# Alternating the products of the two layers of the last stage one by one

## The diff under test

The second layer's products are no longer issued as a block. Step f of a group now issues, for each of the nine pairs (k, j), one product of the first layer of block f and then one of the second layer of block f - 2. Both waits, for the first layer's bank and weights and for the second layer's `g_lo`, stand ahead of the 18 products. Steps 0 and 1 have only first-layer products, steps 16 and 17 only second-layer ones; the transposes of the next group stand ahead of step 17, as before. The order in which products add into any one bank is kept.

```diff
-            def out_block(g, f):
-                i, nf = f % 3, g * K2 + f
-                ready(pe, glo_done, nf)
+            def of_three(dst, c, f, x_hi, x_lo, j, first, last):
+                part = ((wm_hi, x_hi), (wm_hi, x_lo), (wm_lo, x_hi))[j]
+                return pe.matmul(dst, part[0][:, f, c], part[1], start=(first and j == 0), stop=(last and j == 2), skip_group_check=True)
+
+            def hidden(f, k, j):
+                return of_three(FP[f % 3], slice(k * P, (k + 1) * P), f, xT_hi[:, k, :], xT_lo[:, k, :], j, k == 0, k == KD - 1)
+
+            def output(f, k, j):
+                return of_three(OP[k], slice(KD * P + k * P, KD * P + (k + 1) * P), f, g_hi[:, f % 3, :], g_lo[:, f % 3, :],
+                                j, f == 0, f == K2 - 1)
+
+            def await_hidden(g, f):
+                nf = g * K2 + f
+                if f == 0:
+                    ready(pe, xlo_done, g * KD + (KD - 1))
+                free(pe, g6_done, nf, depth3(f))
+                ready(pe, wml_done, f)
+
+            def await_output(g, f):
+                ready(pe, glo_done, g * K2 + f)
                 if f == 0:
                     free(pe, oa_done, g, 1)
                     free(pe, ov_done, g, 1)
-                for k in range(KD):
-                    c = slice(KD * P + k * P, KD * P + (k + 1) * P)
-                    ins = three_part(OP[k], wm_hi[:, f, c], wm_lo[:, f, c], g_hi[:, i, :], g_lo[:, i, :],
-                                     f == 0, f == K2 - 1)
-                ins.then_inc(yf_done, 1)
 
             def group(g, ahead):
-                for f in range(K2):
-                    i, nf = f % 3, g * K2 + f
-                    if f == 0:
-                        ready(pe, xlo_done, g * KD + (KD - 1))
-                    free(pe, g6_done, nf, depth3(f))
-                    ready(pe, wml_done, f)
+                for f in range(K2 + 2):
+                    if f == K2 + 1 and ahead:
+                        transpose_group(g + 1)
+                    if f < K2:
+                        await_hidden(g, f)
+                    if f >= 2:
+                        await_output(g, f - 2)
                     for k in range(KD):
-                        c = slice(k * P, (k + 1) * P)
-                        ins = three_part(FP[i], wm_hi[:, f, c], wm_lo[:, f, c], xT_hi[:, k, :], xT_lo[:, k, :],
-                                         k == 0, k == KD - 1)
-                    ins.then_inc(fp_done, 1)
+                        for j in range(3):
+                            if f < K2:
+                                hid = hidden(f, k, j)
+                            if f >= 2:
+                                out = output(f - 2, k, j)
+                    if f < K2:
+                        hid.then_inc(fp_done, 1)
                     if f >= 2:
-                        out_block(g, f - 2)
-                out_block(g, K2 - 2)
-                if ahead:
-                    transpose_group(g + 1)
-                out_block(g, K2 - 1)
+                        out.then_inc(yf_done, 1)
```

## What the kernel has to compute

```python
def _moe2_ref(x, w_in, w_out):
    h = x @ w_in                       # 3072x384 @ 384x2048
    relu6 = np.clip(h + 3.0, 0.0, 6.0)
    g = h * relu6 / 6.0
    return (g @ w_out).astype(np.float32)   # @ 2048x384

def reference(**kwargs):
    ...
    attn_out = _attn_ref(**attn_kwargs)
    ...
    x = _moe_ref(x=x, **moe_kwargs)
    return _moe2_ref(x=x, **moe2_kwargs)
```

## Where the time went without the edit

| | |
|---|---|
| time, median of 3 runs | 752.32 us (751.54 to 753.69) |
| time of the profiled execution | 753.17 us |
| its span | 751.4 us |
| TensorE (PE) busy | 700.8 us, 93% of the span |
| VectorE (DVE), ScalarE (ACT) busy | 415.7 us, 287.6 us |
| the chain that ended last: TensorE's share | 80% |
| of it, the three lines of `three_part` (L1077, L1078, L1079) | 23% each, all stages |

### Profiler output for the unedited kernel

The page is one execution under the profiler, slowest core; times in us unless marked ns, Lnnn a source line. Parts: engine busy times, 40 slices in busy tenths (PEclk is TensorE's granted clock), DMA queues, the critical chain, the costliest instruction groups (busy, mean ns, idle before and its releaser), DMA issues.

```text
span 751.4 us, 13851 instructions
## 1 busy us (share of the span) xinstructions
PE 700.8 (93%) x4999; PEld 605.4 (81%) x4999; DVE 415.7 (55%) x590; ACT 287.6 (38%) x523; POOL 145.0 (19%) x190
## 2 busy tenths in 40 slices
PE   1899898979999999947999999999999999999997
PEld 1777777769999999946888888888888888888885
DVE  5899999974666767644654433433343343334332
ACT  0234242412555555533543333433243333334332
POOL 8344444212444444440000000000000000000000
PEclk9999999995999999987999999999999999999999
DMA  8788887126565555533430200200020010001001
GB/s 339 259 285 306 305 296 274 65 79 260 186 225 210 201 215 211 203 100 123 114 118 1 84 0 0 84 0 0 0 84 0 0 55 29 0 0 43 0 1 42
DMA packets 27789, 90.10 MB, mean 120 GB/s; under 512 B 4306, under 2 KB 13582, under 8 KB 22516
## 3 DMA queue, kind: packets, MB, share of 16 engines
q1 hardware_dynamic: 17232, 74.03, 27.9%
q10 hardware_dynamic: 7524, 9.47, 3.6%
q0 software_dynamic: 3008, 6.28, 2.5%
HBM read 73.26 MB, written 17.32 MB: 121 GB/s over the span
## 4 chain that ended last, share of the span: by engine, by line
PE 80%; DVE 9%; issue 4%; DMA 2%; POOL 2%; ACT 1%; ACTq 1%; POOLq 0%; DVEq 0%; SPq 0%
PE psum L1077 23%; PE psum L1079 23%; PE psum L1078 23%; PE psum L1013 3%; DVE attention L584 2%; DVE attention L603 2%; DVE attention L620 1%; PE psum L1052 1%; PE psum L1115 1%; DVE attention L611 1%; DMA attention<-wg_in_dram 1%; PE psum L962 1%; PE psum L972 1%; PE psum L1025 1%; PE psum L1073 1%
## 5 line engine op out<-in xcount | busy, mean ns | idle before, releaser
L785 DVE SCALAR_TENSOR_TENSOR last<-last,psum 128x512 f32<-128x512 f32 x96 | 66.0, 687 | 158.0 <-ACT last L915 158.0
L915 ACT ACTIVATE last<-psum,three 128x512 f32<-128x512 f32 x96 | 66.2, 689 | 155.5 <-PE psum L1079 155.5
L1077 PE MATMUL psum<-xT_hi,wm_hi 128*128 128x512 f32 x288 | 113.2, 393 | 1.6 <-DVE xT_lo L770 1.6
L1078 PE MATMUL psum<-xT_lo,wm_hi 128*128 128x512 f32 x288 | 112.7, 391 | 0.0
L1079 PE MATMUL psum<-xT_hi,wm_lo 128*128 128x512 f32 x288 | 112.5, 391 | 0.0
L1077 PE MATMUL psum<-g_hi,wm_hi 128*128 128x512 f32 x288 | 112.5, 391 | 0.0
L1079 PE MATMUL psum<-g_hi,wm_lo 128*128 128x512 f32 x288 | 112.2, 389 | 0.0
L1078 PE MATMUL psum<-g_lo,wm_hi 128*128 128x512 f32 x288 | 112.0, 389 | 0.0
L789 DVE TENSOR_TENSOR g_lo<-last,g_hi 128x512 fp32r<-128x512 f32 x96 | 66.5, 693 | 67.3 <-ACT g_hi L918 67.3
L918 ACT CAST g_hi<-last 128x512 fp32r<-128x512 f32 x96 | 59.7, 622 | 74.6 <-DVE last L785 74.6
L1077 PEld LDWEIGHTS psum<-xT_hi,wm_hi 128*128 128x128 f32 x288 | 54.4, 189 | 14.1 <-issue 2.9
(11 more groups left out here) (137 smaller groups left out, 1131.4 us busy)
## 6 DMA issues: line engine op xcount, KB each, us to landing
experts<-w_in_dram SPq DMA_DIRECT2D x17, 1536.0 KB, 6.7
attention<-wrkv_dram SPq DMA_DIRECT2D x24, 1024.0 KB, 7.1
attention<-wrkv_dram SPq DMA_DIRECT2D x24, 260.0 KB, 4.1
last<-wm_in_dram SPq DMA_DIRECT2D x16, 384.0 KB, 3.2
xa_dram<-attention ACTq DMA_DIRECT2D x24, 192.0 KB, 2.6
xb_dram<-attention ACTq DMA_DIRECT2D x24, 192.0 KB, 3.4
last<-xb_dram SPq DMA_DIRECT2D x6, 768.0 KB, 5.3
out_dram<-last SPq DMA_DIRECT2D x6, 768.0 KB, 3.8
```

The source lines that it names most:

```text
L785: nc.vector.scalar_tensor_tensor(out=g6[i], in0=rel[i], scalar=6.0, in1=FP[i], op0=ALU.min, op1=ALU.mult).then_inc(g6_done, 1)
L915: nc.scalar.activation(rel[i], FP[i], ACT.Relu, bias=three[:, 0:1]).then_inc(rel_done, 1)
L1077: pe.matmul(dst, a_hi, b_hi, start=first, stop=False)
L1078: pe.matmul(dst, a_hi, b_lo, start=False, stop=False)
```

## Measured

The kernel now needs 0.91% more time.

| | before | after |
|---|---|---|
| time, median | 752.74 us (751.54 to 753.69, 4 runs) | 759.90 us (758.17 to 760.16, 4 runs) |
| ratio to before, 95% interval | | 1.0091 (1.0070 to 1.0113) |
| time of the profiled execution, span | 753.17 us, 751.4 us | 760.16 us, 758.4 us |
| last stage, start of its first to start of its last product | 345.62 to 746.00: 400.38 us | 343.03 to 752.97: 409.94 us |

The change makes the kernel 7.2 us slower. From the page after: the share of the engines in the chain that ended last, and the groups of the first product of each layer. TensorE had 80% of the chain before and has 75% after; "issue", ScalarE and VectorE have one or two points more each.

A forecast was written before the change was run, and what follows sets the result against it. TensorE was taken to bound the last stage; 752.3 us plus 6.6 us of waits at six group starts and 1.0 us at the end gave 759.9 us, range 756.5 to 762.5, with slower at 0.84.

The forecast's parts named there:

- The pace: Last stage, TensorE: products start 0.23 us apart whether neighbours add to the same bank or not; nothing counted for alternation.
- The way to a faster kernel: Each of 1728 products falls from 0.227 to 0.213 us, up to 23 us back, near 737 us; chance of faster 0.10.
- Group starts: Start of each of 6 groups: TensorE waits about 1.0 us for g, 1.1 with the restart; 6.6 us in all.
- restart: After each group-start wait on TensorE: raises the cost from about 1.0 us to 1.1 us.
- The end: End of the last group, which has no transposes: TensorE waits about 1.0 us once more.
- The middle of a group and the transposes: Mid-group, 18 products (4.08 us) cover 3.2 us; at group ends block 14's second layer and twelve transposes just cover 3.5 us.
- TensorE was said to be busy up to the end of the span: Last stage, from 352 us to the span's end: TensorE busy without a gap except the input wait at the start.
- The sum: Whole kernel: 752.3 us plus 6.6 us at group starts and 1.0 us at the end, 759.9 us.

## Looking back

### Why the prediction was right

The prediction was 759.9 us and slower; measured were 759.90 us, 7.2 us more than before. The direction and the cause were right. The exact hit is chance: 7.6 us were forecast, the timeline gives 8.6, and the medians differ by 7.2.

- Main cause. TensorE, which bounds the last stage, now stands and waits at the start of every group of 512 tokens and once at the end. There the alternated order issues a block's second layer directly behind the nine first-layer products of the next block, about 2.0 us; before, 18 products lay between. ScalarE and VectorE need 3.2 to 3.5 us to make its input, the high and the low part `g_hi` and `g_lo`. When one more block was put in between, with the alternation kept, the kernel took 751.05 us, as before (ratio 0.9997). When the alternation was taken out and the short distance kept, it took 760.40 us (1.0118). With one step of each group put back in blocks, the one in which the waits at the group starts stood, and the wait moved behind its first-layer block, it took 752.27 us (1.0014). That shows the distance as the cause; of the alternation no effect was seen.
- The pace was said not to depend on the neighbour's bank, since steps to the same and to another bank were equal in the trace before, 0.22 to 0.23 us. Right: 0.23 us in the alternated pairs, too. The way to a faster kernel, a hidden delay that only a strict alternation takes away (up to 23 us), did not occur; with the waits gone it would have shown in the 751.05 us.
- Group starts, forecast at 1.0 us of waiting and 0.1 us of restart each, 6.6 us in all. Measured 0.77, four times 1.34, and 1.15 us of waiting, and 0.07 to 0.08 us of restart each: 7.7 us. Two things are missing in the forecast. First, 0.21 to 0.25 us pass from the end of `g_lo` to the start of the product that waits (418.22 to 418.46). Second, it took the chain of four operations from the last group, 3.2 us; in the second to the fifth it takes 3.4 us (414.85 to 418.22), since two of the gaps between the operations are 0.10 and 0.12 us there instead of 0.03 to 0.04. The trace before shows the 3.4 us already, 415.86 to 419.24 in the second group:

```profile
415.86 0.39 PE L1079 MATMUL psum<-xT_hi,wm_lo 128*128 128x512 f32 x1
...
418.55 0.69 DVE L789 TENSOR_TENSOR g_lo<-last,g_hi 128x512 fp32r<-128x512 f32 x1 [0.85 <-ACT g_hi L918]
```

The next tokens are loaded and results stored at that time; whether these transfers stretch the chain was not tried. In the first group the wait is shorter, although the chain takes 3.5 us: the first products of block 1 still start 0.43 us apart, at the lower clock level (granted clock 0.50 from 345.5 to 347.8 us), and cover more.
- The end, forecast at 1.0 us, took 0.77 us and 0.1 us of restart. The pairing puts the last first-layer product one step ahead of the last pair's end, which the forecast left out, and here only 0.06 us pass from the end of `g_lo` to the next product (750.97 to 751.03).
- The middle of a group and the transposes were said to cover the chain. Right: no wait for `g_lo` stands there.
- TensorE was said to be busy up to the end of the span. Its last product starts at 746.00 of 751.4 us, and at 752.97 of 758.4 us after the change; the same 5.4 us of output follow, so nothing hangs on it.
- The sum. The waits come to 8.05 us, and the first step after a wait is 0.30 to 0.34 instead of 0.23 us, seven times, 0.6 us more: 8.6 us against 7.6 forecast. The last stage grew by 9.56 us between the two profiled executions; 0.7 us of that lie in its first 18 products, which have the same order in both kernels and of which four more ran at 0.43 us. But it began 2.6 us earlier (343.03 against 345.62 us), in stages that the change leaves alone; in the three other variants it began at 343.07 to 343.92 us, so the profiled execution of before was the late one. The median difference, 7.2 us with an interval of 5.3 to 8.5 us, is a little below the 8.6 us. Against the 751.41 us that the kernel before took beside the variants, at another time, it would be 8.5 us.

The Trainium skill, "Perfetto Trace Analysis", section "Optimizing Tensor Performance", advises to let independent groups of matmuls rotate through banks so that the evacuation of one overlaps the matmuls of the next. This case bears on the overlap: with three rotating banks the chain of 3.2 to 3.5 us, whose first two operations read the bank, is hidden as long as 18 products (4.1 us) stand between, and costs 0.8 to 1.3 us where nine or ten do. What TensorE waited for was the result of the chain, not a free bank. Rotating product by product inside that adds nothing (0.23 us at either neighbour).

### What to carry to other kernels

When two dependent layers are pipelined by blocks on one engine, count the work between a producer and its consumer at the start, in the middle and at the end of the loop: interleaving two blocks moves the consumer's first product ahead by a block, and the ramps lose first. A wait that is hoisted ahead of an interleaved pair holds up the half that was ready, too; a lag of one block more, where buffers allow it, took the wait away here (751.05 us). Before changing an order for the sake of banks, compare the starts of products at steps to the same and to another bank in the trace.

### What was not expected of the hardware

From the end of `g_lo` to the product that waits for it, 0.21 to 0.25 us pass at the group starts, but 0.06 us at the end of the last group. In the program two more waits, for the output banks, stand behind the one for `g_lo` at a group start and none at the end; whether they make the difference was not tried.

After each of these waits the first step between products took 0.30 to 0.34 instead of 0.23 us (418.46 to 418.77). The prediction had counted 0.1 us for it, and it is not a matter of the wait for `g_lo`: before the change the first step after the transposes is as long, 0.32 us. The step is longer by as much as the weight load (PEld) of the second product is late: that starts 0.07 to 0.11 us after the first product, where in the running stream it starts 0.01 us after. Why it starts late was not tried. Before the change:

```profile
678.71 0.47 PE L1077 MATMUL psum<-g_hi,wm_hi 128*128 128x512 f32 x1
...
678.80 0.19 PEld L1078 LDWEIGHTS psum<-g_lo,wm_hi 128*128 128x128 f32 x1
679.03 0.39 PE L1078 MATMUL psum<-g_lo,wm_hi 128*128 128x512 f32 x1
```

The granted clock stayed at the higher of its two levels over these waits: in the stretch 400 to 460 us after the change, with TensorE busy for 58.81 of 60 us, it was 1.00. The columns are the length, then each engine's busy us and instructions (PE, PEld, DVE, ACT, POOL), then the clock, DMA share and GB/s:

```profile
400.00:460.00 60.00, 58.81 (x265) 48.42 (x264) 21.84 (x32) 20.91 (x34) 0.00 (x0) 1.00 0.08 26
```

At the lower level (1.2 GHz, granted clock 0.50) ten steps of the first group took 4.26 us (343.60 to 347.86), 0.426 us each, as 512 columns at one per cycle would. By the same count the higher level (2.4 GHz) would give 0.213 us; the step there was 0.227 us (18 products in 4.08 us), and what holds it above was not tried. The Trainium skill, "TensorE: Matmul & The Clock Gate", section "Back-to-back issue gap", gives about 216 ns for an isolated matmul at that width and 131 ns for a sustained stream of weight loads and matmuls; the trace agrees with neither, at 227 ns in such a stream of fp32r products.
